# First stage of a fused attention, channel mix and spatial gate with whole float32 matmuls, and ten undivided down products in each later stage

### What does this kernel compute?

```python
def _attn_ref(q, k, v, S1, S2):                 # q, k, v: (4, 4, 1088, 32), S1, S2: (8, 32)
    def phi(x):
        a = np.einsum('rd,bhsd->bhsr', S1, x)
        b = np.einsum('rd,bhsd->bhsr', S2, x)
        return np.einsum('bhsi,bhsj->bhsij', a, b).reshape(*x.shape[:-1], r * r)
    q_p, k_p = (phi(q), phi(k))
    kv = np.einsum('bhsf,bhsd->bhfd', k_p, v)
    z = np.sum(k_p, axis=2)
    num = np.einsum('bhsf,bhfd->bhsd', q_p, kv)
    den = np.einsum('bhsf,bhf->bhs', q_p, z)[..., None] + 1e-06
    return (num / den).astype(np.float32)

def _moe_ref(x, mu_k, mu_r, w_k, w_v, w_r):      # x: (4, 1088, 128), w_k: (128, 1024), w_v: (1024, 128)
    x_prev = np.concatenate([np.zeros((B, 1, D), dtype=np.float32), x[:, :-1, :]], axis=1)
    xk = mu_k * x + (1.0 - mu_k) * x_prev
    xr = mu_r * x + (1.0 - mu_r) * x_prev
    k = np.maximum(xk @ w_k, 0.0)
    v = k * k @ w_v
    r = 1.0 / (1.0 + np.exp(-(xr @ w_r)))
    return (r * v).astype(np.float32)

def _moe2_ref(x, w_in, w_spatial, b_spatial, w_out):   # w_in: (128, 1024), w_spatial: (1088, 1088), w_out: (512, 128)
    h = np.maximum(x @ w_in, 0.0)
    u, v = (h[..., :d_ff // 2], h[..., d_ff // 2:])
    mu = np.mean(v, axis=-1, keepdims=True)
    var = np.mean((v - mu) ** 2, axis=-1, keepdims=True)
    v_n = (v - mu) / np.sqrt(var + 1e-06)
    v_s = np.einsum('ts,bsd->btd', w_spatial, v_n) + b_spatial[None, :, None]
    gated = u * v_s
    return (gated @ w_out).astype(np.float32)
```

### What does the change do?

- In stage 0 the `up` products and the receptance are whole float32 matmuls too, on the raw weights and on the mixture as it is: no high part and rest of the mixtures there, and the split of `wk` and `wr` moves from the lead to slots 20 and 21. The 24 filler matmuls of that stage are gone.
- The raw spatial weights get places of their own (under their rests), so all their loads are issued at once; the other splits of weights stand in another order, over slots 2 to 21.
- `kraw` shares memory with the gate's tiles, there are three `kab` tiles, and the key projection of the next batch is issued in slots (1, 1) to (1, 3) and not (1, 4) to (1, 6).
- In each of stages 1 to 3 the first ten `down` products are whole float32 matmuls: ScalarE makes the square of these ten, and their high part (ScalarE) and rest (VectorE) are not made. Of the later fourteen squares VectorE makes all; three of them were ScalarE's.

```diff
--- before.py
+++ after.py
@@ -75,45 +75,58 @@
 
 CHANNEL_OUT, Y_HI, Y_LO = 2, 2, 3
 R_SLOT = 3
-K_SLOT = {(1, 4): 0, (1, 5): 1, (1, 6): 2}
+K_SLOT = {(1, 1): 0, (1, 2): 1, (1, 3): 2}
+KF_SLOT = {(1, 4): 0, (1, 5): 1, (1, 6): 2}
 KV_SLOT = {(1, 5): 0, (1, 6): 1, (1, 7): 2}
 KV_MASK = (2, 0)
 
 V_SLOT = {SLOTS[t]: t for t in range(NT)}
 
 FIRST_DVE_SQUARES = (1, 4, 7, 9, 12, 15, 17, 20)
-ACT_SQUARES = (2, 4, 5, 6, 12, 16, 20)
+HEAD_WHOLE = tuple(range(10))
+ACT_SQUARES = HEAD_WHOLE
 
 
 def whole(kind, at):
 
-    return kind == "first" and at < UPS - DOWN_LAG
+    return at < UPS - DOWN_LAG if kind == "first" else at in HEAD_WHOLE
...
+
+    return at in FIRST_DVE_SQUARES if kind == "first" else at % UPS not in ACT_SQUARES
 
 
 FIRST_HI = [at not in FIRST_DVE_SQUARES for at in range(UPS)]
+LATER_HI = [at not in HEAD_WHOLE or at in ACT_SQUARES for at in range(UPS)]
+LATER_DVE = [at not in ACT_SQUARES for at in range(UPS)]
+LATER_SPLIT = [at not in HEAD_WHOLE for at in range(UPS)]
 
 
...
+    if isinstance(i, int) and i == 0:
+        return sum(FIRST_HI[:at + 1])
+    return sum(FIRST_HI) + (i - 1) * sum(LATER_HI) + (sum(LATER_HI[:at + 1]) if at >= 0 else at + 1)
 
 
 def k2_by_dve(i, at):
 
-    mine = [a not in ACT_SQUARES for a in range(UPS)]
     if isinstance(i, int) and i == 0:
         return sum(a in FIRST_DVE_SQUARES for a in range(at + 1))
-    return len(FIRST_DVE_SQUARES) + 1 + (i - 1) * sum(mine) + (sum(mine[:at + 1]) if at >= 0 else 0)
+    return len(FIRST_DVE_SQUARES) + 1 + (i - 1) * sum(LATER_DVE) + (sum(LATER_DVE[:at + 1]) if at >= 0 else 0)
 
...
 
-    return max(at + 1 - (UPS - DOWN_LAG), 0) if isinstance(i, int) and i == 0 else DOWN_LAG + (i - 1) * UPS + at + 1
-
-
-PREPARED = ["wk", "wr", "ws0", "ws1", "ws2", "ws3", "ws4", "win", "wout", "wv", "ws5", "ws6", "ws7", "half", "bias"]
-PREP_AT = {n + 1 if n < 8 else 2 * n - 7: name for n, name in enumerate(PREPARED[2:])}
-assert max(PREP_AT) < UPS - 2
+    if isinstance(i, int) and i == 0:
+        return max(at + 1 - (UPS - DOWN_LAG), 0)
+    return DOWN_LAG + (i - 1) * sum(LATER_SPLIT) + (sum(LATER_SPLIT[:at + 1]) if at >= 0 else at + 1)
+
+
+PREPARED = ["win", "wout", "ws0", "ws1", "ws2", "ws3", "ws4", "ws5", "ws6", "ws7", "half", "bias", "wv", "wk", "wr"]
+PREP_AT = dict(zip((2, 3, 5, 6, 7, 10, 11, 13, 14, 15, 17, 18, 19, 20, 21), PREPARED))
+assert len(PREP_AT) == len(PREPARED) and max(PREP_AT) < UPS - 2
 HEAD = 2
...
@@ -266,7 +279,7 @@
 
 
     ws_hi = [put(f"ws_hi{s}", [P, S], F32R) for s in range(FULL)]
-    ws_lo = [put(f"ws_lo{s}", [P, S], F32R) for s in range(FULL)]
+    raw_ws, ws_lo = zip(*[value_and_lo(f"ws{s}", [P, S]) for s in range(FULL)])
     ws_both = put("ws_both", [P, S], F32R)
     ws_bias = put("ws_bias", [P, S], F32R)
...
@@ -310,8 +323,7 @@
                 put("kp2", [P, 3, H * FEAT], F32, at=cursor[0] - 4 * (S + HALFT))]
     vraw = put("vraw", [P, NT, 2 * VW], F32, at=k_at + 4 * 3 * H * FEAT)
     assert 3 * H * FEAT + VROOM <= 4 * HALF
-    kraw = put("kraw", [P, S], F32)
-    kab = [put(f"kab{n}", [P, 2, 3, H * R], F32) for n in range(2)]
+    kab = [put(f"kab{n}", [P, 2, 3, H * R], F32) for n in range(NG)]
     qab = put("qab", [P, 2, 3, H * R], F32)
 
     r, k2_lo = zip(*[value_and_lo(f"k2_{n}", [P, GMAX]) for n in range(3)])
...
@@ -320,9 +332,7 @@
     xk_f, xk_lo = value_and_lo("xk", [P, GMAX])
     xr_hi = put("xr_hi", [P, GMAX], F32R)
     xr_f, xr_lo = value_and_lo("xr", [P, GMAX])
-    xk_first = [(put(f"xk1_{n}_hi", [P, GMAX], F32R, at=u_at + 4 * GMAX * 2 * n),
-                 put(f"xk1_{n}", [P, GMAX], F32, at=u_at + 4 * GMAX * (2 * n + 1)),
-                 put(f"xk1_{n}_lo", [P, GMAX], F32R, at=u_at + 4 * GMAX * (2 * n + 1))) for n in range(2)]
+    xk_first = [put(f"xk1_{n}", [P, GMAX], F32, at=u_at + 4 * GMAX * n) for n in range(2)]
 
     qraw = put("qraw", [P, GMAX], F32)
...
@@ -335,7 +345,8 @@
     bn = put("bn", [P, NT, 6], F32)
     mv = put("mv", [P, NT, 2], F32)
     rstd = put("rstd", [P, NT], F32)
-    wv_f = put("wv_f", [P, NFF, D], F32, at=cursor[0])
+    wv_f = put("wv_f", [P, NFF, D], F32)
+    kraw = put("kraw", [P, S], F32, at=cursor[0])
     gt_hi = put("gt_hi", [P, GMAX], F32R)
     gt, gt_lo = zip(*[value_and_lo(f"gt_{n}", [P, GMAX]) for n in range(2)])
...
@@ -348,8 +359,7 @@
     raw_wr = stage("raw_wr", 1, [P, D])
     raw_wout = put("raw_wout", [P, NC, D], F32, at=stage_at[1] + 4 * D)
     raw_win = stage("raw_win", 2, [P, FF])
-    WS_SLOT = [3, 4, 5, 6, 7, 0, 1, 2, 3]
-    raw_ws = [stage(f"raw_ws{s}", WS_SLOT[s], [P, S]) for s in range(NT)]
+    raw_half = stage("raw_half", 3, [P, S])
     raw_bias = stage("raw_bias", 4, [P, S])
 
...
@@ -384,13 +394,13 @@
 
         return (Sb[0], Sb[1], Q, Dn)[unit % LAST_HEAD] if kind == "last" else Sb[unit % HEAD]
 
-    def xk_place(kind, g):
-
-        return xk_first[g - 1] if kind == "first" and g in (1, 2) else (xk_hi, xk_f, xk_lo)
-
-    def mixture(kind, g, k):
-
-        return xk_place(kind, g) if k == 0 else (xr_hi, xr_f, xr_lo)
+    def whole_mix(kind, g):
+
+        return kind in ("lead", "first") and g < NG
+
+    def mixed(kind, g, k):
+
+        return xr_f if k else xk_first[g - 1] if kind == "first" and g in (1, 2) else xk_f
 
     def value_tile(t):
...
@@ -408,6 +418,7 @@
         def load_k(b):
 
             wait(sp, sm["kp_set"], b * NG)
+            wait(sp, sm["out_used"], (b - 2) * UNITS)
             sp.dma_start(kraw[:, :], kT[b]).then_inc(sm["k_in"], 16)
 
...
@@ -484,23 +495,16 @@
         for at in (BIAS_HI, BIAS_LO):
             g_.memset(vn_bias[at:at + 1, :].bitcast(F32), 1.0).then_inc(sm["ones_set"], 1)
         pool.wait_ge(sm["v_in"], 32)
-        for s in range(5):
+        for s in range(FULL):
             load_ws(s)
-        pool.wait_ge(sm["w_lo"], prepared("wk"))
-        load_ws(5)
-        pool.wait_ge(sm["w_lo"], prepared("ws0"))
         for half in range(2):
-            g_.dma_start(raw_ws[FULL][64 * half:64 * half + 64, :], wsT[FULL * P:S, :]).then_inc(sm["w_sp8"], 16)
-        pool.wait_ge(sm["w_lo"], prepared("ws1"))
+            g_.dma_start(raw_half[64 * half:64 * half + 64, :], wsT[FULL * P:S, :]).then_inc(sm["w_sp8"], 16)
         pool.wait_ge(sm["ones_set"], 2)
         g_.memset(raw_bias[64:128, :], 0.0).then_inc(sm["bias_clear"], 1)
         g_.dma_start(raw_bias[0:HALFT, :], wsT[FULL * P:S, :]).then_inc(sm["w_b"], 16)
         pool.wait_ge(sm["bias_clear"], 1)
         for at in (BIAS_HI, BIAS_LO):
             g_.dma_start(raw_bias[at:at + 1, :], b_sp).then_inc(sm["w_b"], 16)
-        pool.wait_ge(sm["w_lo"], prepared("wout"))
-        load_ws(6)
-        load_ws(7)
 
...
@@ -570,8 +574,8 @@
             def k_maps(g):
 
                 pb = bank(("kproj", g))
-                wait(act, sm["kp_set"], kb * NG + g - 1)
-                maps(kab[(kb * NG + g) % 2 if kind != "full" else g % 2], pb, g)
+                wait(act, sm["kp_set"], kb * NG)
+                maps(kab[g], pb, g)
 
             def maps(ab, pb, g):
...
@@ -603,9 +607,11 @@
                 copy(xT[:, 1:1 + n], pb[:, 0:n]).then_inc(sm["a_drained"], 1)
 
             def mix_hi(G, n, g, k):
+
+                if whole_mix(kind, g):
+                    return
                 act.wait_ge(sm["mix_b"], 2 * G + k + 1)
-                hi, x, _ = mixture(kind, g, k)
-                copy(hi[:, 0:n], x[:, 0:n]).then_inc(sm[("xk_hi", "xr_hi")[k]], 1)
+                copy((xk_hi, xr_hi)[k][:, 0:n], mixed(kind, g, k)[:, 0:n]).then_inc(sm[("xk_hi", "xr_hi")[k]], 1)
 
             def relu(g, j):
...
@@ -679,12 +685,9 @@
                 k_maps(1)
                 k_maps(2)
                 q_maps(0, -1)
-                prepare_hi("wk")
                 q_turned(0, n, -1, 0)
                 q_turned(0, n, -1, 1)
-                prepare_hi("wr")
                 x_out(0, n, -1)
-                mix_hi(0, n, 0, 0)
                 return
             if kind == "last":
                 for t in range(NT):
...
@@ -857,7 +860,7 @@
 
             def mix(G, n, g, k):
 
-                dst = mixture(kind, g, k)[1][:, 0:n]
+                dst = mixed(kind, g, k)[:, 0:n]
                 if k == 0:
                     drained(("x", g - 1))
                 v_.tensor_scalar(dst, xT[:, 1:1 + n], mu[:, k:k + 1], None, ALU.mult).then_inc(sm["mix_a"], 1)
@@ -866,9 +869,11 @@
                                         in1=dst, op0=ALU.mult, op1=ALU.add).then_inc(sm["mix_b"], 1)
 
             def mix_lo(G, n, g, k):
-                hi, x, lo = mixture(kind, g, k)
-                dve.wait_ge(sm[("xk_hi", "xr_hi")[k]], G + 1)
-                v_.tensor_tensor(lo[:, 0:n], x[:, 0:n], f32(hi[:, 0:n]), ALU.subtract) \
+                if whole_mix(kind, g):
+                    return
+                hi, lo = ((xk_hi, xk_lo), (xr_hi, xr_lo))[k]
+                dve.wait_ge(sm[("xk_hi", "xr_hi")[k]], G + 1 - NG)
+                v_.tensor_tensor(lo[:, 0:n], mixed(kind, g, k)[:, 0:n], f32(hi[:, 0:n]), ALU.subtract) \
```

(68 more changed lines are left out.)

### What did one profiled run look like?

One profiled execution on the slowest core, in us unless ns is written; L12 is line 12 of the kernel. 1 busy time (PEld: TensorE's weight loads), 2 busy tenths in 40 slices (PEclk: granted clock), 3 DMA queues, 4 the chain that ended last, 5 costly groups with the idle time before them and its releaser, 6 DMA issues.

```text
span 507.5 us, 8124 instructions
## 1 busy us (share of the span) xinstructions
PE 476.7 (94%) x2835; PEld 447.0 (88%) x2835; DVE 277.5 (55%) x585; ACT 242.0 (48%) x523; POOL 52.6 (10%) x97
## 2 busy tenths in 40 slices
PE   8887989989999998999999999898899999999996
PEld 8765878978999998887999999787799998899996
DVE  4477668887242436987344333889625324852221
ACT  2398558864323434866323333786334333632221
POOL 4020001420000000321000000133000000420000
PEclk9999999999999999999999999999999999999999
DMA  8753001002000000102000000000000000000000
GB/s 258 284 163 105 0 17 57 2 2 61 1 2 31 2 17 13 57 1 61 0 0 0 31 0 15 28 0 2 0 1 0 17 17 0 14 1 1 15 17 13
DMA packets 12284, 16.57 MB, mean 33 GB/s; under 512 B 1184, under 2 KB 10272, under 8 KB 12256
## 3 DMA queue, kind: packets, MB, share of 16 engines
q1 hardware_dynamic: 10656, 10.89, 6.8%
q0 software_dynamic: 1456, 5.30, 3.1%
q10 hardware_dynamic: 144, 0.00, 0.0%
HBM read 13.96 MB, written 2.23 MB: 32 GB/s over the span
## 4 chain that ended last, share of the span: by engine, by line
PE 74%; DVE 16%; issue 5%; ACT 4%; POOL 1%; DVEq 0%; ACTq 0%; POOLq 0%
PE bank L1076 20%; PE bank L1078 18%; PE bank L1077 18%; PE bank L1115 3%; DVE vn_lo L950 2%; PE bank L1151 2%; DVE bn L932 2%; PE bank L1184 2%; PE bank L1083 2%; PE bank L1138 2%; PE bank L1239 2%; PE bank L1240 2%; DVE k L898 1%; DVE k_lo L909 1%; PE bank L1101 1%
## 5 line engine op out<-in xcount | busy, mean ns | idle before, releaser
L1076 PE MATMUL bank<-ws_hi,vn_hi 128*128 128x384 f32 (+1 forms) x384 | 128.3, 334 | 7.5 <-DVE vn_lo L950 6.1
L1078 PE MATMUL bank<-ws_hi,vn_lo 128*128 128x384 f32 (+1 forms) x384 | 126.1, 328 | 0.0
L1077 PE MATMUL bank<-ws_lo,vn_hi 128*128 128x384 f32 (+1 forms) x384 | 126.1, 328 | 0.0
L1076 PEld LDWEIGHTS bank<-ws_hi,vn_hi 128*128 128x128 f32 x384 | 72.1, 188 | 13.7 <-DVE vn_lo L950 11.0
L1077 PEld LDWEIGHTS bank<-ws_lo,vn_hi 128*128 128x128 f32 x384 | 72.2, 188 | 0.4
L1078 PEld LDWEIGHTS bank<-ws_hi,vn_lo 128*128 128x128 f32 x384 | 72.2, 188 | 0.0
L614 ACT ACTIVATE k<-bank 128x384 f32<-128x384 f32 (+1 forms) x96 | 45.1, 470 | 48.9 <-PE bank L1078 47.3
L650 ACT ACTIVATE u<-bank 128x384 f32<-128x384 f32 (+1 forms) x48 | 22.8, 474 | 74.5 <-PE bank L1078 74.2
L509 POOL TENSOR_TENSOR rstd<-mv,scalars 128x1 f32<-128x1 f32 x36 | 17.3, 480 | 363.4 <-DVE mv L936 363.4
L966 DVE TENSOR_TENSOR gt_lo<-gt,gt_hi 128x384 fp32r<-128x384 f32 (+1 forms) x48 | 25.6, 534 | 50.8 <-ACT gt_hi L525 50.7
L525 ACT ACTIVATE gt_hi<-gt 128x384 fp32r<-128x384 f32 (+1 forms) x48 | 24.3, 506 | 57.3 <-PE bank L1078 41.0
(11 more groups left out here) (127 smaller groups left out, 915.5 us busy)
## 6 DMA issues: line engine op xcount, KB each, us to landing
raw_ws<-wsT POOLq DMA_DIRECT2D x8, 544.0 KB, 6.1
kraw<-kT SPq DMA_DIRECT2D x4, 544.0 KB, 4.1
vraw<-vx SPq DMA_DIRECT2D x4, 528.0 KB, 4.3
qraw<-qT SPq DMA_DIRECT2D x8, 192.0 KB, 3.4
outT<-ob SPq DMA_DIRECT2D x8, 192.0 KB, 1.9
qraw<-qT SPq DMA_DIRECT2D x4, 160.0 KB, 2.2
outT<-ob SPq DMA_DIRECT2D x4, 160.0 KB, 1.8
raw_ws<-wsT POOLq DMA_DIRECT2D x2, 272.0 KB, 4.1
```

The lines of the kernel that those rows point to most:

```text
L1076: mm(dst, w[0], x[0], start=start, stop=False)
L1077: mm(dst, w[0], x[1], start=False, stop=False)
L1078: return mm(dst, w[1], x[0], start=False, stop=stop)
```

### What were the times without the change?

| | |
|---|---|
| median of 3 runs | 508.95 us (508.83 to 511.29) |
| the profiled execution's own time | 509.3 us |
| its span | 507.5 us |
| TensorE matmul (PE) busy | 476.7 us, 94% |
| VectorE (DVE) busy | 277.5 us, 55% |
| ScalarE (ACT) busy | 242.0 us, 48% |
| chain that ended last | PE 74%, DVE 16%, issue 5%, ACT 4% |
| granted TensorE clock | 0.998 of full speed |

### What was predicted before the run?

ScalarE was taken to bound the first half of stage 0, VectorE that of later stages. Stage 0 -3, earlier first up -1 and later stages -4.5 (-9 relief, +4.5 whole products) gave -8.5: 500.5 us, between 493 and 507.

### What happened to the run time?

The kernel now needs 1.4% less time.

The changed kernel takes 502.37 us, the median of 4 runs (501.4 to 503.19), beside 509.02 us for the kernel before on the same chip. The ratio is 0.9857, 95% interval 0.9833 to 0.9882: faster by 1.4%. The profiled execution took 502.39 us, with a span of 500.6 us.

What follows compares the result with a forecast made beforehand.

Steps and rivals of the forecast that it cites:

- lead and stage 0: Lead and stage 0: -3 us from less work, part of -5.5 hidden, and -1 us from an earlier first up.
- VectorE and ScalarE relieved in the heads of stages 1 to 3: Heads of stages 1 to 3: less work on both engines makes TensorE's waits mostly vanish, -9 us for three stages.
- thirty whole down products dearer on TensorE: Stages 1 to 3: each whole down product among split ones costs TensorE +0.15 us, +4.5 us for thirty.
- the wait for y: Later stages: TensorE's waits for y and normalised values, 8.7 us over three stages, should mostly vanish.
- the restarts after waits: Later stages: latencies after each wait, estimated at about as much again as the 8.7 us of visible waits, should mostly vanish.
- The 0.61 us from which the forecast started: TensorE: a split product takes 0.61 us from start to start, beside 0.64 for a whole one.
- The fillers: Stage 0 on TensorE: 24 fillers of 0.18 us go, about -3.5 us net of dearer products, counting only in the second half.
- The first up product: Start of stage 0: the first up no longer waits for a split mixture, about -1 us.
- The fear of the loads: Stage 0: longer load chain and late wk and wr splits stall entry to stage 1; part of the 512 us case, slower 0.07.

Runs made afterwards that it cites:

- the kernel with the stage 0 part and the keys late: Changed kernel with split down products in the heads of stages 1 to 3 and the key projection back in slots (1, 4) to (1, 6): 506.05 us.

### Why was the prediction right in the sum and wrong in its parts?

The prediction was 500.5 us, in 493 to 507, and faster with a chance of 0.85; the time is 502.37 us, 6.65 us less than before where 8.5 were forecast. One cause was missed altogether and three terms were too large. Part of the closeness is luck: without the missed cause the measured parts add up to about 4.75 us, little more than half of what was forecast. In the measured times:

| cause | forecast | measured |
|---|---|---|
| lead and stage 0 | -4 us | about -3.4 us (509.47 to 506.05, both on one chip) |
| key projection of the next batch three slots earlier | not in the sum | about -1.9 us (what is left of 509.01 to 503.74, on another chip) |
| VectorE and ScalarE relieved in the heads of stages 1 to 3 | -9 us | -4.05 us (503.74 to 499.69) |
| thirty whole down products dearer on TensorE | +4.5 us | +2.7 us (499.69 to 502.37) |

The first two figures are less sure than the others: together they are 5.3 us, but the kernel with the stage 0 part and the keys late ran from 504.69 to 508.62 us, and on another chip. The lengths of the stages at a granted clock of 1.00 divide the 5.3 us much the same way: early keys take 1.2 us off each of stages 1 and 2 and add about 0.5 us to stage 0.

**The main cause is none alone.** The largest part is the lead and stage 0, with its whole products and without its fillers and splits of mixtures: about 3.4 us of the 6.65. The move of the key projection gave about 1.9 us more. With the key projection alone moved in the kernel before, the time was 505.55 us beside 509.47 us, 3.9 us less; the two gains overlap, since both together gave 5.3 us and not 7.3. The ten whole products in the head of each later stage, the part of the change that reads as its core, gave 1.4 us (503.74 us without them, 502.37 with them).

**Missed: the place of a small independent product.** The prediction costed what became shorter or longer on each engine and gave no price to products that only moved. In the head of a full stage (stages 1 and 2, which also project the keys of the next batch) TensorE waits in slots 9 to 11 for the last normalised values, up to 0.67 us at a time. The three key projections, 0.58 us each, which need none of these values, stood in slots 12 to 14. Moved ahead of those waits they fill them. Slots 13 and 14, where TensorE has no gap, lose them; slot 12 gains nothing, since the wait for the gated product behind it grew from 0.25 to 0.87 us. That is 1.2 us per full stage, in the kernel with the changed stage 0 as in the kernel before. Stage 3, which projects no keys, had 110.36 us with late keys and with early ones.

**Right mechanism, too large: the relief of VectorE.** VectorE did fall from 26.48 to 20.49 us in 30, and TensorE's waits for normalised values from 13 to 5. But it was taken that the wait for y would go as well, and that the restarts after waits were worth another 8.7 us, 9 us in all for the relief. The wait for y did not move: 2.6 us in three, before and after. It leads from the last down product of a stage through VectorE to the first of the next, and it kept its length though VectorE had 6 us less to do in 30: a dependency and no lack of VectorE's time. The wait for the gated product even grew, from 1.4 to 2.6 us. With both engines relieved and the ten products issued as three matmuls each, the kernel took 4.05 us less than with the heads as they were (499.69 against 503.74 us).

**Right sign, too large: the price of the whole products.** 0.15 us each was taken, 0.09 measured, as the price of putting them among split ones. The 0.15 held 0.03 us for the product itself and the rest for a switch between the two kinds of matmul. The timelines show no such switch behind a whole product. The kernel after, start and duration:

```profile
204.42 0.81 PE L1190 MATMUL bank<-k,wv_f 128*128 128x384 f32 x2
205.06 1.45 PE L1153 MATMUL bank<-kv,qfT 128*128 128x66 f32 x12
...
330.71 0.81 PE L1190 MATMUL bank<-k,wv_f 128*128 128x384 f32 x2
331.06 0.64 PE L1078 MATMUL bank<-y_hi,win_hi 128*128 128x384 f32 x1
331.53 0.34 PE L1079 MATMUL bank<-y_lo,win_hi 128*128 128x384 f32 x1
```

Ahead of other float32 work a whole product takes 0.64 us to the next start. Ahead of an fp32r matmul the next start is recorded after 0.35 us already and the one behind it 0.47 us later: 0.82 us for the two, and less the usual 0.17 of the fp32r matmul that leaves 0.65. So a whole product costs 0.64 to 0.65 us in both places, against 0.53 us for three fp32r matmuls among others, 0.12 us more. The 0.61 us from which the forecast started was a split product right behind float32 work, whose first matmul takes 0.26 us to the next start and not 0.17. The time shows less than 0.12 us each, since not every one of the ten costs that: in stage 3 one has 0.81 us to the next start, and 0.82 as three matmuls, and one stands behind float32 work, where it costs 0.04 us.

**Why stages 1 and 2 gained nothing from the whole products and stage 3 did.** With the heads of the three stages left split, stages 1 and 2 took 118.76 and 118.85 us, with them changed 118.80 and 118.86; stage 3 went from 110.55 to 108.93 us. In stages 1 and 2 the early key projections had already filled part of the waits that the relief takes away. That this is the reason is argued from the timelines: the changed heads with the keys late were not tried, and there they might have given more than 1.4 us. Worked out from the timeline of stage 1: its idle time on TensorE falls from 4.05 to 3.40 us, and the rest of its time rises from 114.71 to 115.40 us. In stage 3 the idle time falls from 5.44 to 3.51 us, for a rest that rises from 105.11 to 105.42 us.

**Stage 0: -4 us was taken, about -3.4 came, less 0.5 for the early keys.** That whole and split products nearly balance on TensorE there (0.64 us against 0.61) was right. The fillers were counted at 0.18 us each where TensorE is near full; put back, all 24 cost 1.25 us in the median, 0.05 each, and 2.4 us in the profiled execution. The first up product did start 1.2 us earlier in the profiled execution (20.92 to 19.72), but runs with the same stage 0 started it at 20.3 to 20.5 us and ended the stage at the same 76.5 to 76.7 us, so that start is not what counts. How the rest, 1 to 2 us, divides between the splits of mixtures that fell away and the new order of the splits of weights was not tried.

**The fear of the loads.** That loading everything at once would stall the entry to stage 1 was named as the way to be slower. w_out did land later (18.5 us after its issue, 11.2 before), and ScalarE waited 1.5 us for it, in the chain that ended last. With w_out let through ahead of half of the spatial weights the wait was gone and the time was the same, 502.31 us: ScalarE waited 1.0 us longer for TensorE instead. The Trainium skill, DMA: Bandwidth & Descriptors, section Queues, rings and completion order, has each DMA engine go round the queues that hold work; the later landing of a load on one queue when more were put on the other agrees with it (18.5 us with all of them issued, 9.3 us with half held back).

### What carries over to other kernels?

Before you shorten the operations ahead of a wait, look for small work that depends on nothing there and stands just behind, in slots that are full: moving three matmul groups of 0.58 us took 1.2 us off each of two stages and cost no engine any work. Taking 7 us or more of VectorE's work out of each of three heads gave 4.05 us, of which the dearer products left 1.4. Two cures for the same wait may not add up (3.9 us for the early keys alone, about 1.9 us beside the new stage 0; nothing from the changed heads in the two stages with early keys), so try each alone and in a stage where the other can't act. A load in the chain that ended last is only a suspect: taking its wait away gave nothing, because the waits for TensorE grew.

### What was unexpected of the hardware?

- The fp32r matmul behind a whole float32 product is recorded 0.35 us after it and takes 0.47 us to the next start, where 0.17 is usual. That looks like a cost of the change of type and is none: the two together take 0.82 us, which is 0.65 and 0.17. A whole product of 384 columns costs 0.64 to 0.65 us whatever follows, three fp32r ones 0.53 us.
- The profile records a whole float32 matmul as two. The Trainium skill, FP8 and Floating Point Precision, section TensorE Precision Notes, states four passes through the array for true float32; the distance of 0.64 us, 3.7 times the 0.17 us of a single fp32r matmul of the same 384 columns, roughly agrees.
- Removing all 24 fillers left the granted clock of stage 0 at 1.00, with TensorE busy 24.81 of 28 us in its first half.
